# A decay-attention and two-MoE kernel: key transposes moved behind the decay sums and the bonus, and decay sums made of 8 products instead of 16

### What is the reference?

```python
def _attn_ref(r, k, v, w, u):
    state = zeros((B, H, D, D))
    for t in range(S):
        kt, vt, rt, wt = k[:, :, t], v[:, :, t], r[:, :, t], w[:, :, t]
        cur = einsum('bhd,bhe->bhde', u[None] * kt, vt)
        y[:, :, t] = einsum('bhd,bhde->bhe', rt, state + cur)
        state = wt[:, :, :, None] * state + einsum('bhd,bhe->bhde', kt, vt)
    return y

# x = y as (3072 tokens, 384)
# soft MoE: logits = x @ phi (32 slots); slot_input = softmax over tokens(logits).T @ x
#           8 experts of relu(slot_input @ w1) @ w2; x = softmax over slots(logits) @ slot_out
# gated layer: ((x @ w_a) * (x @ w_b)) @ w_out
```

### What does the change do?

In the decay sums, the product for one chunk and one head (64 rows and 64 columns of the array) becomes a product for one chunk and a pair of heads (64 rows and 128 columns), writing all 128 partitions of the output; 16 products become 8. In the loop over the units, the four transposes of the keys of n+1 move from before the decay sums of n+2 to behind the bonus transpose of n+1, just ahead of the product of attention and values.

```diff
                 for a in range(HP):
-                    for c, h in corners:
-                        last = mm(e_pos[half(h), c, a], lnw[half(c), b % 2, 2 * a + h], mask[half(c)], start=a == 0)
+                    for c in range(2):
+                        last = mm(e_pos[:, c, a], lnw[half(c), b % 2, 2 * a:2 * a + 2], mask[half(c)], start=a == 0)
                 last.then_inc(pe_sums, 1)
...
                     if b + 2 < B:
-                        keys_back(q, b + 1)
                         decay_sums(q, b + 2)
                         bonus_sums(q, b + 2, bonT_ps)
                         bonus_back(q, b + 1)
+                        keys_back(q, b + 1)
                     elif b + 1 < B:
-                        keys_back(q, b + 1)
                         with pe.If(q < NQ - 1):
                             decay_sums(q + 1, b + 2 - B)
                             bonus_sums(q + 1, b + 2 - B, bonT_ps)
                         bonus_back(q, b + 1)
+                        keys_back(q, b + 1)
                     else:
                         with pe.If(q < NQ - 1):
-                            keys_back(q + 1, 0)
                             decay_sums(q + 1, b + 2 - B)
                             bonus_sums(q + 1, b + 2 - B, bonT_ps)
                             bonus_back(q + 1, 0)
+                            keys_back(q + 1, 0)
                     attend(q, b)
```

### Where does the old version spend its time?

How to read it: one execution, slowest core, us unless ns; L and a number is a source line. 1 busy time by engine, 2 the same in 40 slices (tenths; PEclk the granted TensorE clock), 3 DMA queues, 4 the chain that set the end, 5 groups by cost and what they waited for, 6 DMA issues and landing times.

```text
span 306.0 us, 12844 instructions
## 1 busy us (share of the span) xinstructions
PE 279.6 (91%) x5414; PEld 216.2 (71%) x5414; DVE 140.7 (46%) x282; ACT 133.4 (44%) x332; POOL 127.3 (42%) x144
## 2 busy tenths in 40 slices
PE   8497789999999999998589999868999999999995
PEld 7375668878888878787345565434555499999995
DVE  1144144655565564636563242339854353332220
ACT  3444356665757657662342222130000465444442
POOL 4754445756564656541178887126441000000000
PEclk9689799999999999999999999997999999999999
DMA  7827378888978998917942999940000012222222
GB/s 254 310 60 256 117 254 267 286 312 261 337 273 280 308 311 283 325 66 267 381 174 58 338 378 412 398 175 0 0 2 0 0 54 77 78 80 77 83 95 79
DMA packets 28489, 59.42 MB, mean 194 GB/s; under 512 B 2480, under 2 KB 21552, under 8 KB 28464
## 3 DMA queue, kind: packets, MB, share of 16 engines
q1 hardware_dynamic: 28464, 59.11, 55.4%
HBM read 54.38 MB, written 4.72 MB: 193 GB/s over the span
## 4 chain that ended last, share of the span: by engine, by line
PE 86%; DVE 3%; issue 3%; DMA 2%; POOL 2%; ACT 1%; SPq 1%; DVEq 0%; POOLq 0%
PE bank L958 21%; PE cum L958 18%; PE xp L958 18%; PE sc L958 14%; PE bank L1033 5%; PE bank L1068 4%; DMA w_in<-in_w_dram 2%; PE bank L1156 2%; PE cum L1000 2%; PE xp L1156 1%; POOL cc L528 1%; PE sc L1197 1%; POOL q L544 1%; DVE qq L904 1%; SPq L372 0%
## 5 line engine op out<-in xcount | busy, mean ns | idle before, releaser
L488 POOL TENSOR_TENSOR kk<-rk_in,e_neg 128x512 f32<-128x512 f32 x24 | 28.3, 1178 | 51.3 <-ACT e_neg L563 51.3
L763 DVE TENSOR_TENSOR rr<-rk_in,cum 128x512 f32<-128x512 f32 x24 | 16.5, 688 | 63.4 <-PE xp L958 53.6
L494 POOL TENSOR_TENSOR rkT<-rk_in 128x512 f32<-128x512 f32 x24 | 30.6, 1275 | 7.9 <-DMA rk_in<-in_rk_dram 7.7
L958 PE MATMUL bank<-g_hi,c_hi 128*128 128x384 f32 x96 | 32.2, 335 | 0.0
L958 PE MATMUL bank<-g_hi,c_lo 128*128 128x384 f32 x96 | 32.1, 334 | 0.0
L958 PE MATMUL bank<-g_lo,c_hi 128*128 128x384 f32 x96 | 32.1, 334 | 0.0
L528 POOL TENSOR_TENSOR cc<-c_row 128x512 f32<-128x512 f32 x24 | 27.5, 1144 | 11.1 <-ACT c_row L642 5.4
L958 PE MATMUL xp<-v_in,att 64*64 64x48 f32 x768 | 27.2, 220 | 1.3 <-DVE att L778 1.0
L958 PEld LDWEIGHTS xp<-v_in,att 64*64 64x64 f32 x768 | 24.3, 134 | 4.3 <-issue 1.6
L936 DVE TENSOR_TENSOR c_lo<-ccT_a,c_hi 128x512 fp32r<-128x512 f32 x18 | 12.4, 691 | 30.8 <-ACT c_hi L707 30.8
L544 POOL TENSOR_TENSOR q<-bT,aT 128x512 f32<-128x512 f32 x12 | 15.6, 1301 | 23.2 <-DVE qq L904 11.7
(11 more groups left out here) (172 smaller groups left out, 596.4 us busy)
## 6 DMA issues: line engine op xcount, KB each, us to landing
rk_in<-in_rk_dram SPq DMA_DIRECT2D x24, 512.0 KB, 4.2
w_early<-in_moe_w_dram SPq DMA_DIRECT2D x12, 512.0 KB, 5.9
w_early<-in_moe_w_dram SPq DMA_DIRECT2D x8, 768.0 KB, 6.7
w_late<-in_moe_w_dram SPq DMA_DIRECT2D x4, 1536.0 KB, 8.4
w_early<-in_moe_w_dram SPq DMA_DIRECT2D x4, 1536.0 KB, 10.1
w_in<-in_w_dram SPq DMA_DIRECT2D x24, 192.0 KB, 3.3
v_in<-in_v_dram SPq DMA_DIRECT2D x24, 192.0 KB, 5.1
out_dram<-o_sb SPq DMA_DIRECT2D x24, 192.0 KB, 1.9
```

The source lines that it names most:

```text
L488: g.tensor_tensor(by_chunk(kk[:, n % 2]), by_chunk(rk_in[:, n % RKB, 1]), dec, ALU.mult).then_inc(kk_done, 1)
L494: g.tensor_tensor(rkT[:, n % 2], rk_in[:, n % RKB, 0], rk_in[:, n % RKB, 1], ALU.mult).then_inc(rk_done, 1)
L763: ve.tensor_tensor(by_chunk(rr[:, n % 2]), by_chunk(rk_in[:, n % RKB, 0]), e_pos[:, :, :, 0:TC], ALU.mult).then_inc(rr_done, 1)
L958: return t_.matmul(o, lhsT, rhs, start=start, stop=stop, skip_group_check=True)
```

### How long did it take before?

| what | value |
|---|---|
| measured, median of 3 runs | 308.3 us (303.69 to 308.99) |
| the profiled execution's own time | 307.7 us |
| its span in the profile | 306.0 us |
| PE busy | 279.6 us (91%), 5414 matmuls |
| PEld busy (weight loads, overlapping PE) | 216.2 us (71%) |
| DVE, ACT, POOL busy | 140.7, 133.4, 127.3 us |
| mean granted TensorE clock | 0.978 of full |
| DMA | 59.42 MB, mean 194 GB/s |

### What was expected?

The prediction took TensorE to bound the attention stage: a unit falls from 4.91 to at best 4.8 us, 24 x 0.1 = 2.4 us, of which 2 came off 308.3, giving 306.3 us, range 302.5 to 310.5.

### Did it help?

New time over old: 1.026, so slower.

The changed kernel took 314.69 us (median of 4 runs, 313.58 to 315.44) against 307.46 us for the kernel before beside it: a ratio of 1.026, with a 95% interval of 1.020 to 1.032. That is slower, by 7.2 us, and outside the range given. Ratios and intervals are taken over the fast runs alone, so they are not quite the quotients of the medians. The profiled execution took 314.96 us, its span was 313.2 us.

A forecast was written before the change was run, and what follows sets the result against it.

The forecast's parts named there:

- the attention stage is bound by TensorE: Attention stage: one unit's chain of waits stays on TensorE, 4.91 us; about 24 units make some 118 us of the span.
- The step that failed: Decay sums: 16 records in two bands take about what 32 in four quadrants take, 0 to 0.1 us won a unit.
- The row for it: Profile row behind the decay-sum estimate: value product, 32 records on two quadrants 1.06 us, next product on four 0.61.
- The moved transposes: Key transposes behind another full-array transpose: same work, one change of array shape less, 0.05 to 0.1 us won a unit.
- The ring through ScalarE's later key copy: Decay sums, bonus, transposes, copy, exponentials, queries: forecast at 4.8 us, nearly the whole period, so a unit is at best 4.8.
- The margin: ScalarE in attention: exponentials end near 84.6, 0.2 us before the queries could start anyway.
- The way to the slower side that the forecast named: Longer ring handovers, decay sums wait for queries: unit 5.2 us, 7 us more, 315 us; slower by over 2% given 0.10.

### Why was the prediction wrong?

- **That the attention stage is bound by TensorE was right.** The chain of waits of a unit is TensorE's before and after, and its growth is the kernel's: 20.89 to 22.39 us a block of four units.

- **The step that failed: that 16 wide records in two row bands would take what 32 narrow ones in four quadrants take, or up to 0.1 us less.** They took 1.04 us a unit in place of 0.63. This is the main cause of the measured outcome: with the wide decay sums alone, and the transposes where they were, the kernel took 313.5 us (ratio 1.024, interval 1.015 to 1.032), and with the transposes moved alone 305.33 us (ratio 0.993, interval 0.989 to 0.998). The forecast counted the array's work, rows by columns by streamed columns, which is indeed the same. What sets the time is the weight loads in each band or quadrant. With 65 streamed columns, the records of one of them follow each other every 58 ns with loads of 64 columns, every 85 ns with loads of 96 and every 112 ns with loads of 128, which is 0.83 ns a column and some 5 ns. With loads of 128 columns and twice the streamed columns it is still 112 ns, and half as many of these took 0.64 us. Bands and quadrants work at the same time: one band by itself also gets a record every 112 ns. So the narrow form has four quadrants with 8 records of 58 ns each, and the wide form two bands with 8 records of 112 ns each. The wide form has half the records and half the places for them, and every load is twice as wide and takes twice as long.

- The Trainium skill, TensorE: Matmul & The Clock Gate, section "LDWEIGHTS (loading the stationary operand)", says that a load takes time by its columns and not by its rows, 128 columns at P/1.2 ns being 107 ns. The traces agree on the columns and on the size, 0.83 ns a column, or 107 of the 112 ns between two records of a band; the number of rows was not varied. The Trainium skill, TensorEngine Tiling (Array Packing), section "Key Properties", says that different tiles load weights and multiply in parallel. The traces agree for the two 64x128 bands: with both at work each gets a record every 112 ns, as one band does by itself.

- **The row for it was read wrongly.** The product of attention and values, which keeps to two quadrants, took 1.06 us for 32 records, where the next product of the same count took 0.61 on four. It was taken as a sign that half the records in two bands would be even. Its two quadrants have 16 records each, one every 58 ns. Half of them would be about even, but with loads of 64 columns; the wide products load 128, and 58 ns became 112.

- **The moved transposes save 0.05 to 0.1 us a unit: right in sign, smaller in the end.** Their piece of the chain fell from 0.59 to 0.44 us, but 0.14 us of "issue" and 0.07 us of a longer decay piece appeared in front of the decay sums, which now follow the state products directly. With the move alone a single unit was 4.97 us and a block 20.78 against 20.89 us, 0.03 us a unit. The profiles don't place the 1.3 us between the medians in the attention: it ended at 148.89 against 148.52 us, and what was shorter were the layers behind it (155.8 against 157.5 us).

- **The ring through ScalarE's later key copy did not close.** The copy did come later, with the transposes, and with the move alone the exponentials ended at 85.32 us, 0.34 us ahead of the queries, which started at 85.66 when TensorE's carried-in product ended. The margin was forecast at 0.2. In the changed kernel it is the same 0.34 us: the exponentials end at 81.51 and the queries start at 81.85.

- **The size.** 0.41 us more decay sums, less what the move gives back, is the 0.38 us a unit read from the blocks. Over the sixteen units from 49 us on that is 6.0 us. In the profiled executions the units before them cost nothing: the kernel before had 5.5 us of gaps there (2.88 us in one of them) and the changed kernel 0.7. That the longer products took the gaps in was not shown. The tail of the attention adds 0.25 us, and 1.3 us comes behind it, where a stretch of the changed kernel ran at a granted clock of 0.81. This last part also differs between kernels with the same code there (155.8 us with the move alone, 157.9 with the wide sums alone), so it is not put down to the change. The way to the slower side that the forecast named gave 315 us, and 314.69 was measured, but by another mechanism than the one it named.

### What carries over to other kernels?

Cost a group of short fp32 matmuls by the busiest band or quadrant: its number of records times the larger of weight load and stream. Here 64x64 and 64x128 products had 8 records in each place, and the load twice as wide made 0.63 into 1.04 us. Halving the number of products by doubling the width of the load gains nothing when it also halves the places that work at the same time. Order small products so that all quadrants have work at the same time. Compare starts of single records in the timeline, not averages over a group: 65 and 94 ns a record looked like a partial overlap, and both were 112 ns in each band. When work is moved to save a change of array shape, look at what stands in front of its old neighbour afterwards; the wait may only have moved.

### What was not expected of the hardware?

- A 64x128 band with 65 or 130 streamed columns got a record every 112 ns, whether the other band worked or not. Using the bands one behind the other took 0.46 us a unit more than in turn, and 14 us of the kernel (314.69 against 329.09 us), by an order of loops.
- Weight loads of 32 columns less saved 27 ns a record in each band (112 against 85 ns), and streaming twice the columns for half the loads saved 0.40 us of 1.04.
- The same sixteen 64x64 products took 0.63 us in the order of the four corners and 0.91 us with two quadrants at a time, with a record every 58 ns in each working quadrant in both.
- Moved behind another transpose, the four key transposes took 0.44 us in place of 0.59, and 0.14 us of "issue" and 0.07 us of a longer piece appeared ahead of the decay sums. What these are stays open.
